# Two fused MLPs behind an agent attention: the tensor array as two halves of 64 rows

### What is the reference?

```python
agent_v = softmax(scale * agents @ k.T) @ v          # 49 x 128
x = softmax(scale * q @ agents.T) @ agent_v          # 12480 x 128
h = x @ w_in1
g = where(h >= 1, h, where(h <= -1, 0, (h + 1) ** 2 / 4))
y = g @ w_out1                                       # MLP1
r = maximum(y @ w_in2, 0)
out = (s * r * r + b) @ w_out2                       # MLP2
```

### What was edited?

From item 24 to the last item of MLP1 (376 places), each product over 128 rows is written as two products over 64 rows: half 0 over rows 0 to 63, half 1 over rows 64 to 127. Products of half 0 and half 1 alternate in the program, and neighbours write to different PSUM banks. Half 1 of a sum starts once half 0 of the same sum has ended. MLP1's scores are made of three half products, where two full ones made four: the lo of the probabilities times the lo of `m` is left out. At odd places a copy of the probabilities with the two groups of rows exchanged, made by two DMAs per chunk, serves as the moving operand, so that even places have two halves 0 and one half 1, odd places one half 0 and two halves 1. `y` alternates between two banks from chunk to chunk, and the jobs use the one that is free; query scores are made two chunks ahead, at place 11, and the transposition at place 6. The lags of the second products go from 2 to 3.

```diff
-LAG1 = 2
-LAG2 = 2
-MLP2_DELAY = LAG1 + 6
+LAG1 = 3
+LAG2 = 3
+MLP2_DELAY = 8
-J_SCORES = 3
-J_SCORES_LATE = 7
-J_TURN_P = 12
-J_TURN_P_LATE = 14
+J_SCORES = MLP2_DELAY + LAG2
+J_TURN_P = 6
+HALF = 64
...
+        y_banks = [y_ps, job_ps]
...
+        def in_halves(i, j):
+            return FIRST_ITEMS <= i * TILES + j < ITEMS
...
+            def swap_probs(c, slot):
+                sp.wait_ge(probs_t_ready, c + 1)
+                sp.dma_start(as_f32(probs_swap[LOW:ROWS, slot]), as_f32(probs_t[0:n_agents, slot])).then_inc(probs_swapped[slot], 16)
+                sp.dma_start(as_f32(probs_swap[0:n_agents, slot]), as_f32(probs_t[LOW:ROWS, slot])).then_inc(probs_swapped[slot], 16)
...
+            halves = [slice(0, HALF), slice(HALF, 128)]
+            agent_rows = [slice(0, n_agents), slice(LOW, ROWS)]
...
+            def h1_half(i, phase, j, half, part):
+                n, place, there = item(i, phase, j, 0)
+                odd = j % 2
...
+                if half == 1 and part == 0:
+                    pe.wait_ge(h1_half_done, n - FIRST_ITEMS + 1)
+                columns, rows = width(n), agent_rows[half]
+                weights = (m_hi, m_lo)[part][rows, j * 128:(j + 1) * 128]
+                moving = probs_swap[rows, phase, 0:columns] if odd else probs_t[rows, phase, 0:columns]
+                mm = pe.matmul(h1_bank(n, place), weights, moving, start=(half == 0 and part == 0), stop=(half == 1 and part == odd),
+                               skip_group_check=True)
+                if half == 0 and part == 1 - odd:
+                    mm.then_inc(h1_half_done, 1)
+                if half == 1 and part == odd:
+                    mm.then_inc(h1_ready, 1)
...
+            def y_half(i, phase, j, half, part):
+                n, place, there = item(i, phase, j, LAG1)
+                f, c = place % TILES, n // TILES
...
+                if half == 1 and part == 0:
+                    pe.wait_ge(y_half_done, n - FIRST_ITEMS + LAG1 + 1)
+                columns, rows, slot = width(n), halves[half], place % SPLIT_RING
+                weights = (w_out1_hi, w_out1_lo, w_out1_hi)[part][rows, f * 128:(f + 1) * 128]
+                moving = (g1_hi, g1_hi, g1_lo)[part][rows, slot, 0:columns]
+                mm = pe.matmul(y_bank(c)[:, 0:columns], weights, moving, start=(f == 0 and half == 0 and part == 0),
+                               stop=(f == TILES - 1 and half == 1 and part == 2), skip_group_check=True)
+                if part == 2:
+                    mm.then_inc((y_half_done, g1_used)[half], 1)
...
+            def odd_place(i, phase, j):
+                at, before = (i, phase, j), (i, phase, j - 1)
...
+                    h1_half(*at, 0, 0)
+                    o_half(*before, 1, 1)
+                    h2_half(*at, 0, 0)
+                    o_half(*before, 1, 2)
+                    h2_half(*at, 0, 1)
+                    y_half(*before, 1, 0)
+                    h2_half(*at, 0, 2)
+                    y_half(*before, 1, 1)
+                    o_half(*at, 0, 0)
+                    y_half(*before, 1, 2)
+                o_half(*at, 0, 1)
+                h1_half(*at, 1, 0)
+                o_half(*at, 0, 2)
+                h1_half(*at, 1, 1)
+                y_half(*at, 0, 0)
+                h2_half(*at, 1, 0)
+                y_half(*at, 0, 1)
+                h2_half(*at, 1, 1)
+                y_half(*at, 0, 2)
+                h2_half(*at, 1, 2)
```

More of the change, by code:

```diff
@@ L152, in build_program @@
         probs_t = sb("probs_t", [ROWS, CHUNKS_PER_TRIP, W], F32R)
+        probs_swap = sb("probs_swap", [ROWS, CHUNKS_PER_TRIP, W], F32R)
         start_only = ExitStack()
@@ L236, in build_program @@
         probs_t_ready = sem("probs_t_ready")
+        probs_swapped = [sem(f"probs_swapped{n}") for n in range(CHUNKS_PER_TRIP)]
+        job_half_done = sem("job_half_done")
+        h1_half_done = sem("h1_half_done")
+        h2_half_done = sem("h2_half_done")
+        y_half_done = sem("y_half_done")
+        o_half_done = sem("o_half_done")
         h1_ready = sem("h1_ready")
@@ L279, in second_lags @@
                 return [LAG_FIRST]
[L280 to L285, removed]
+            return [LAG_FIRST, LAG1] if i == 1 and j == 0 else [LAG1]
         def split_lags(i, j):
@@ L294, in y_step @@
         def y_step(i):
-            return LAG1 if isinstance(i, int) and i == 1 else LAG1 - 1
+            return LAG1 - 1
         def width(n):
@@ L318, in h1_before, with scores_now, turns_now, step_of_scores @@
             return last_first(h1_ps[n % H1_BANKS]) + 1
[L320 to L328, removed]
+        def scores_now(i, j):
+            return j == J_SCORES and i + 2 < CHUNKS
+        def turns_now(i, j):
+            return j == J_TURN_P and 1 <= i and i + 1 < CHUNKS
+        def step_of_scores(i, j):
+            return j - J_SCORES if i + 2 < CHUNKS else -1
+        def y_bank(c):
+            return y_banks[c % 2]
+        def job_bank(i):
+            return y_banks[(i + 1) % 2]
+        def in_halves(i, j):
+            return FIRST_ITEMS <= i * TILES + j < ITEMS
         def after_mlp1(i):
@@ L436, in _ @@
                 sp.sem_inc(out_slot_free[slot], 16)
+            def swap_probs(c, slot):
+                sp.wait_ge(probs_t_ready, c + 1)
+                sp.dma_start(as_f32(probs_swap[LOW:ROWS, slot]), as_f32(probs_t[0:n_agents, slot])).then_inc(probs_swapped[slot], 16)
+                sp.dma_start(as_f32(probs_swap[0:n_agents, slot]), as_f32(probs_t[LOW:ROWS, slot])).then_inc(probs_swapped[slot], 16)
             def iteration(turns, phase):
                 i = turns * CHUNKS_PER_TRIP + phase
-                c, slot, there = chunk(i, phase, 1)
-                if jobs(i, phase):
+                if i + 2 < CHUNKS:
+                    c, slot, there = chunk(i, phase, 2)
                     at_least(sp, t_scored, c - IO_RING + 1)
                     load_q(c, slot)
+                if 0 <= i and i + 1 < CHUNKS:
+                    swap_probs(i + 1, (phase + 1) % CHUNKS_PER_TRIP)
                 c, slot, there = chunk(i, phase, -2)
@@ L460, in score_q @@
                 pe.wait_ge(q_loaded[slot], turns * 16 + 16)
-                if isinstance(c, int) and c == 2:
+                if c == 2:
                     pe.wait_ge(m_split, 4)
@@ L552, in _ @@
                     pe.wait_ge(consts_ready, 9)
-                    turn_probs(0)
+                    turn_probs(0, job_ps)
                 if n == KV_BLOCKS - 2:
@@ L561, in _ @@
                 fold_values(n)
-            turn_probs(1)
+            turn_probs(1, job_ps)
             pe.wait_ge(agent_v_t_ready, 1)
@@ L592, in sum_w_out2, with y_bank_free @@
                     mm.then_inc(bias_summed, 1)
+            def y_bank_free(c):
+                if 1 <= c and c + 1 < CHUNKS:
+                    pe.wait_ge(t_shifted, c + 2)
+                at_least(pe, y_ready, c - 1)
             def multiply_g1(i, phase, j, lag):
@@ L597, in multiply_g1 @@
                     f = place % TILES
+                    c = n // TILES
                     if f == 0:
-                        at_least(pe, y_ready, i)
-                    if isinstance(i, int) and n == 0:
+                        y_bank_free(c)
+                    if n == 0:
                         pe.wait_ge(w_out1_split, 1)
+                    if n == ITEMS - LAG1:
+                        pe.wait_ge(g1_used, n)
                     pe.wait_ge(g1_split, n + 1)
-                    slot = place % SPLIT_RING
+                    slot, columns = place % SPLIT_RING, width(n)
@@ L605, in multiply_g1 @@
                     hi, lo = w_out1_hi[:, f * 128:(f + 1) * 128], w_out1_lo[:, f * 128:(f + 1) * 128]
-                    pe.matmul(y_ps[:, 0:width(n)], hi, g1_hi[:, slot, 0:width(n)], start=(f == 0), stop=False)
-                    pe.matmul(y_ps[:, 0:width(n)], lo, g1_hi[:, slot, 0:width(n)], start=False, stop=False)
-                    mm = pe.matmul(y_ps[:, 0:width(n)], hi, g1_lo[:, slot, 0:width(n)], start=False, stop=(f == TILES - 1))
+                    pe.matmul(y_bank(c)[:, 0:columns], hi, g1_hi[:, slot, 0:columns], start=(f == 0), stop=False, skip_group_check=True)
@@ L609, in multiply_g1, with score_half @@
+                    pe.matmul(y_bank(c)[:, 0:columns], lo, g1_hi[:, slot, 0:columns], start=False, stop=False, skip_group_check=True)
+                    mm = pe.matmul(y_bank(c)[:, 0:columns], hi, g1_lo[:, slot, 0:columns], start=False, stop=(f == TILES - 1),
+                                   skip_group_check=True)
                     mm.then_inc(g1_used, 1)
+            halves = [slice(0, HALF), slice(HALF, 128)]
+            agent_rows = [slice(0, n_agents), slice(LOW, ROWS)]
+            def score_half(i, phase, half, t):
+                c, slot = i + 2, (phase + 2) % IO_RING
+                if half == 0 and t == 0:
+                    pe.wait_ge(q_loaded[slot], 16 * len(range(slot, c + 1, IO_RING)))
+                    pe.wait_ge(probs_t_ready, c)
```

(229 more changed lines are left out.)

12 lines of the change are left out of this document (6 added, 6 removed).

### What does the profiler show before the change?

The page is one execution under the profiler, slowest core; times in us unless marked ns, Lnnn a source line. Parts: engine busy times, 40 slices in busy tenths (PEclk is TensorE's granted clock), DMA queues, the critical chain, the costliest instruction groups (busy, mean ns, idle before and its releaser), DMA issues.

```text
span 1097.1 us, 16823 instructions
## 1 busy us (share of the span) xinstructions
PE 1081.7 (99%) x5353; PEld 901.3 (82%) x5353; DVE 910.9 (83%) x1461; ACT 926.3 (84%) x1748; POOL 839.1 (76%) x1222
## 2 busy tenths in 40 slices
PE   8899999999999999999999999999999999999998
PEld 7767888888888888888888888888888888888886
DVE  4688888888888888888888888888888888888876
ACT  3387888888888888888888888888889889888887
POOL 1677888888888888888888888888888888888850
PEclk9899999999999999999999999999999999999999
DMA  9700000000000000000000000000000000000000
GB/s 360 300 1 1 1 20 19 1 20 20 1 20 19 1 20 20 1 20 19 1 20 20 1 19 20 1 20 20 1 19 20 1 20 19 1 19 10 1 10 18
DMA packets 12152, 30.86 MB, mean 28 GB/s; under 512 B 1600, under 2 KB 8224, under 8 KB 11680
## 3 DMA queue, kind: packets, MB, share of 16 engines
q1 hardware_dynamic: 12064, 29.80, 7.7%
HBM read 23.40 MB, written 6.39 MB: 27 GB/s over the span
## 4 chain that ended last, share of the span: by engine, by line
PE 96%; DVE 2%; ACT 1%; DMA 1%; issue 0%; POOL 0%; SPq 0%; ACTq 0%; DVEq 0%; POOLq 0%
PE ps_y L606 8%; PE ps_h L645 8%; PE ps_h L647 8%; PE ps_o L674 8%; PE ps_o L676 8%; PE ps_h L646 8%; PE ps_o L675 8%; PE ps_h L624 8%; PE ps_y L608 8%; PE ps_h L625 8%; PE ps_y L607 8%; PE ps_job L468 2%; PE ps_h L493 1%; PE ps_job L476 1%; PE ps_y L521 1%; DMA sb_kv_ring<-in_k 1%
## 5 line engine op out<-in xcount | busy, mean ns | idle before, releaser
L1104 POOL TENSOR_TENSOR sb_g_lo<-sb_square,sb_g_hi 128x500 fp32r<-128x500 f32 x376 | 479.9, 1276 | 31.3
L972 DVE SCALAR_TENSOR_TENSOR ps_h<-sb_square,ps_h 128x500 f32<-128x500 f32 (+1 forms) x400 | 271.9, 680 | 117.4 <-ACT sb_square L746 115.6
L754 ACT ACTIVATE sb_g_hi<-ps_h 128x500 fp32r<-128x500 f32 (+1 forms) x400 | 235.7, 590 | 99.9 <-DVE ps_h L972 99.7
L957 DVE SCALAR_TENSOR_TENSOR sb_g_lo<-ps_h,sb_g_hi 128x500 fp32r<-128x500 f32 (+1 forms) x400 | 270.8, 677 | 23.9 <-ACT sb_g_hi L754 13.7
L962 DVE TENSOR_SCALAR sb_below<-ps_h 128x500 f32<-128x500 f32 (+1 forms) x376 | 254.0, 676 | 10.0 <-PE ps_h L625 9.4
L775 ACT ACTIVATE sb_relu<-ps_h 128x500 f32<-128x500 f32 (+1 forms) x400 | 235.6, 589 | 23.2 <-PE ps_h L647 9.8
L784 ACT ACTIVATE sb_square<-sb_relu 128x500 f32<-128x500 f32 (+1 forms) x400 | 245.9, 615 | 0.8
L746 ACT ACTIVATE sb_square<-sb_below 128x500 f32<-128x500 f32 (+1 forms) x376 | 231.5, 616 | 0.0
L1102 POOL TENSOR_SCALAR sb_g_hi<-sb_square 128x500 fp32r<-128x500 f32 x376 | 226.9, 604 | 0.0
L1101 POOL TENSOR_TENSOR sb_gate<-sb_ones 1x1 f32<-1x1 f32 x376 | 69.7, 185 | 147.7 <-ACT sb_square L784 147.7
L606 PE MATMUL ps_y<-sb_g_hi,sb_w_out_hi 128*128 128x500 f32 (+1 forms) x400 | 160.3, 401 | 1.7 <-DVE sb_g_lo L957 1.4
(11 more groups left out here) (111 smaller groups left out, 1253.7 us busy)
## 6 DMA issues: line engine op xcount, KB each, us to landing
sb_q_ring<-in_q SPq DMA_DIRECT2D x25, 250.0 KB, 2.9
sb_kv_ring<-in_v SPq DMA_DIRECT2D x12, 512.0 KB, 13.9
out<-sb_out_ring SPq DMA_DIRECT2D x24, 250.0 KB, 2.1
sb_kv_ring<-in_k SPq DMA_DIRECT2D x11, 512.0 KB, 10.0
sb_w_stage<-in_moe_w_out SPq DMA_DIRECT2D x2, 1024.0 KB, 12.0
sb_w_stage<-in_moe_w_in SPq DMA_DIRECT2D x1, 1024.0 KB, 17.0
sb_w_in<-in_moe_w_in SPq DMA_DIRECT2D x1, 768.0 KB, 13.9
sb_kv_ring<-in_k SPq DMA_DIRECT2D x2, 256.0 KB, 3.3
```

The lines of the kernel that those rows point to most:

```text
L957: nc.vector.scalar_tensor_tensor(g1_lo[:, slot, 0:columns], h1_bank(n, place), 0.0, as_f32(g1_hi[:, slot, 0:columns]), ALU.max, ALU.subtra ...
L972: nc.vector.scalar_tensor_tensor(h, square1[:, place % WORK_RING, 0:width(n)], 1.0, h, ALU.min, ALU.add).then_inc(g1_summed, 1)
L1104: nc.gpsimd.tensor_tensor(g2_lo[:, place % SPLIT_RING, 0:columns], square, as_f32(hi), ALU.subtract).then_inc(g2_split, 1)
```

### How fast was the old version?

| | |
|---|---|
| time, median of 3 runs | 1097.97 us |
| profiled execution: span | 1097.1 us |
| TensorE busy | 1081.7 us (99%), 5353 products |
| weight loads busy | 901.3 us (82%) |
| ScalarE busy | 926.3 us (84%) |
| VectorE busy | 910.9 us (83%) |
| GpSimd busy | 839.1 us (76%) |
| chain of waits that ended last | TensorE 96% of the span, VectorE 2%, ScalarE 1%, DMA 1% |

### Did it help?

Run time stayed within half a per cent, up by 0.22%.

The kernel after takes 1101.39 us (median of 9 runs, 1100.53 to 1103.45), the kernel before beside it 1099.43 us (9 runs, 1097.64 to 1101.36). The ratio is 1.0022, with an interval of 1.0012 to 1.0031: 0.2% slower, where 3% faster was forecast. The profiled execution spans 1098.7 us, against 1097.1 us before.

A forecast was written before the change was run, and what follows sets the result against it. The prediction took TensorE, busy throughout from 200 to 400 us, as the limit. From 1098 us it took 42 for the halves, added 3 for wider lags and 4 for stalls: 1063 us; likeliest 1062, range 1038 to 1122.

The forecast's parts named there:

- a shared path for the weight loads: TensorE, steady places: loads serve one half at a time, 2.57 us a place, kernel near 1132 us; slower overall 0.28.
- The gain of the halves: TensorE, places 24 to 399: halves run side by side, a place costs 2.37 us, 0.11 less, 42 us in all.
- Small stalls should return: Steady places: ScalarE and VectorE's loop, pushed by VectorE's chunk jobs, takes back 3 to 6 us.
- The loop of ScalarE and VectorE: MLP1 places: rounding to relu, square and sum pass one item around, 2.26 us, only 0.11 us under the new place.
- The ends: End of the kernel: the wider lags add a place or two, about 3 us.

### Why was the prediction wrong?

The forecast was 1062 us, with a range from 1038 to 1122 us, and 0.28 for slower; measured were 1101.39 us. The time lies inside that range, and its direction is the other one. That it lies inside is luck: the one way to be slower that the forecast named, a shared path for the weight loads, did not happen.

- **The gain of the halves was right.** Forecast was that two halves run side by side, so 10.5 pairs instead of 11 products of 0.225 us a place, 0.1125 us less, 42 us in all. The trace after shows two half products in every 0.23 us, and with TensorE's wait for the output bank taken away a chunk fell from 41.21 to 39.41 us: 1.80 us, which is 16 x 0.1125.
- **The main cause of the result is a wait that the forecast did not have.** All output sums go into one bank, which ScalarE has to empty before the next chunk's first output product. With full products this product came 1.65 us after the last one of the chunk had ended; ScalarE's copy began 0.30 us after that end and was done 0.58 us before the bank was needed. Cut in halves, the second half of the last sum runs into the next place, and the next chunk's first half product could follow about 1.28 us after it. But ScalarE, behind two squares in its program, came to the copy 1.73 us after it (430.35 against 428.62). TensorE stood 1.27 us per chunk, 30.7 us in 23 waits, and in doing so made VectorE and ScalarE late too. Without this wait the kernel took 1062.80 us instead of 1101.39 us: 38.6 us, nearly the whole gain.
- **The dose agrees.** With the copy one operation earlier TensorE waited at most 0.8 us and the kernel took 1086.72 us, with the copy two operations earlier 0.2 us and 1074.32 us.
- **The step that failed** is the sentence "Small stalls should return ... I take back 3 to 6 us". The loop of ScalarE and VectorE, and VectorE's jobs in it, were named rightly as tight: in the kernel after, the chain that ended last runs through them for 20.5 of the 40.9 us of a chunk. But the forecast took what they lose for small stalls, and put TensorE's wait for the one copy that frees the output bank at nothing. What had to be looked for is the time between the last product into a bank and the next chunk's first, set against the time at which ScalarE gets to its copy. The shorter time can be read from the order in which the new program writes its half products, and the copy's position from ScalarE's program; how late ScalarE comes there, 1.73 us, only the trace after shows.
- **The loop of ScalarE and VectorE** was forecast at 2.26 us a place; undisturbed places took 2.32 to 2.33 us. It is close below TensorE's 2.37 us, so it has little room to catch up after the chunk's jobs, and that is probably why the copy comes so late; no run changes the loop alone. By itself it was not the limit: with the wait for the bank taken away the chunk gained the full 1.80 us.
- **The way to the slower side** was named wrongly as well. It had the two halves share the path for weight loads at 0.1225 us a load, 2.57 us a place. In the trace the loads of both halves overlap, and from 130 to 1060 us TensorE's only waits are the 23 for the copy.
- **The ends** were forecast at 3 us and cost 8.3 us. At the start the first item in halves came 3.0 us later than before (its gate's square at 95.14 instead of 92.13 us), and the first chunk from there took 43.35 us instead of 41.13, so that the kernel was 5.2 us behind. TensorE's granted clock was 0.50 there, the lower of its two levels (1.2 GHz), from 96 to 100 us; from 92 to 96 us TensorE had been busy for 3.13 of 4 us. With full products and the same lags the clock stayed at 1.00, and the kernel was 2.7 us behind after the same chunk: the lags and moved jobs make about half.
- **At the other end** the last two waits for the copy were 2.09 and 2.22 us instead of 1.27. From 1040 to 1044 us TensorE was busy for 1.78 of 4 us, and from 1044 to 1047 us the clock was 0.52. From the gate's square of item 376 to its end the kernel took 3.1 us longer than before. Between the two ends 21 chunks gained 0.32 us each, 6.7 us, which leaves the 1.6 us by which the profiled execution is longer.

With one bank TensorE has to wait, since the next chunk's first product overwrites the sums that the copy still has to read. The Trainium skill says in "PSUM — Partial Sum Buffer", section "PSUM bank collisions raise a hardware error", that two engines must not touch the same bank and partitions at the same time and that the chip does not arbitrate, so that software has to order them. The runs here show only the price of that order, 1.27 us per chunk; none leaves the order out while both engines use the bank.

### What carries over to other kernels?

When products are cut or reordered, look at every bank that is used once more as soon as it is emptied: take the time between the last product into it and the first of the next round, in the new order, and set it against the time at which the emptying engine gets to its copy. A copy that used to be free can then sit on the path of all engines, and its position in an in-order program (here 0.5 us per operation ahead of it, 23 times) can decide over the gain: two operations earlier gave back 27 of the 42 us. Before a gain is written off as another engine's limit, take the one wait away: here that gave back 38.6 us in a single run.

### What did the runs show of the hardware?

Weight loads of the two halves run at the same time. After TensorE's wait, when both halves start together, the timeline of the kernel after has:

```profile
431.95 0.18 PEld L734 LDWEIGHTS ps_job<-sb_g_hi,sb_w_out_lo 64*128 64x128 f32 x1
431.95 0.19 PEld L714 LDWEIGHTS ps_h<-sb_y_lo,sb_w_in_hi 64*128 64x128 f32 x1
```

A load of 64 rows is as long as one of 128 rows: the first group is from the kernel after, the second from the kernel before (mean ns behind the busy time).

```profile
L714 PEld LDWEIGHTS ps_h<-sb_y_lo,sb_w_in_hi 64*128 64x128 f32 x752 | 141.5, 188 | 6.3
```
```profile
L646 PEld LDWEIGHTS ps_h<-sb_y_lo,sb_w_in_hi 128*128 128x128 f32 x400 | 76.1, 190 | 15.7
```

The Trainium skill says in "TensorE: Matmul & The Clock Gate", section "LDWEIGHTS (loading the stationary operand)", that the number of columns sets the time of a load and the number of rows does not; these two groups agree, with 188 and 190 ns for 128 columns. This fits with twice the number of loads costing nothing: with the wait for the output bank taken away, 1828 loads lay beside 1829 products in 200 us, where 914 lay beside 914 before, and TensorE had no gap.
